# One DMA for each transfer of an FFT filter stage: real and imaginary rows side by side, the filter whole in SBUF

**Profiler page.** One profiled execution on the slowest core, in us unless ns is written; L12 is line 12 of the kernel. 1 busy time (PEld: TensorE's weight loads), 2 busy tenths in 40 slices (PEclk: granted clock), 3 DMA queues, 4 the chain that ended last, 5 costly groups with the idle time before them and its releaser, 6 DMA issues.

```text
span 1289.0 us, 13794 instructions
## 1 busy us (share of the span) xinstructions
PE 1226.2 (95%) x5272; PEld 977.0 (76%) x5272; DVE 751.9 (58%) x1134; ACT 335.8 (26%) x576; POOL 163.9 (13%) x106
## 2 busy tenths in 40 slices
PE   4748899999999999999999999999999999999998
PEld 1216578887787678788988898888888888889887
DVE  0566943755765774575564564664664663664665
ACT  4561221225324422322122122121121121121222
POOL 3338930101200300100100100100100100100000
PEclk8797999999999999999999999999999999999999
DMA  8984650003301500100001000001001000000000
GB/s 248 180 237 147 200 144 17 1 17 85 94 1 54 140 12 17 47 1 17 17 1 34 1 1 31 1 1 34 1 1 34 1 1 17 1 1 17 1 17 15
DMA packets 38594, 60.67 MB, mean 47 GB/s; under 512 B 4352, under 2 KB 25920, under 8 KB 38528
## 3 DMA queue, kind: packets, MB, share of 16 engines
q1 hardware_dynamic: 36384, 52.71, 15.5%
q0 software_dynamic: 1872, 6.82, 1.7%
q10 hardware_dynamic: 272, 0.26, 0.1%
HBM read 41.02 MB, written 18.74 MB: 46 GB/s over the span
## 4 chain that ended last, share of the span: by engine, by line
PE 89%; DMA 5%; DVE 2%; SPq 1%; ACT 1%; issue 1%; DVEq 0%; ACTq 0%
PE pre L880 16%; PE pre L882 16%; PE pre L881 16%; PE acc L880 12%; PE acc L882 11%; PE acc L881 11%; DMA filt<-filt_dram 2%; PE acc L865 2%; DMA x<-x_dram 1%; PE acc L858 1%; PE acc L844 1%; PE pre L826 1%; DMA b_in<-a_scratch 1%; ACT filt L632 1%; DVE gl L772 1%
## 5 line engine op out<-in xcount | busy, mean ns | idle before, releaser
L765 DVE TENSOR_TENSOR sig<-sig,pre 128x512 f32<-128x512 f32 (+1 forms) x336 | 227.0, 676 | 402.4 <-PE pre L882 278.0
L665 ACT ACTIVATE sig<-pre 128x512 f32<-128x512 f32 (+1 forms) x336 | 197.9, 589 | 791.3 <-PE pre L882 728.4
L772 DVE TENSOR_TENSOR gl<-sig,gh 128x512 fp32r<-128x512 f32 (+1 forms) x336 | 269.3, 801 | 11.6
L880 PE MATMUL pre<-xh,w1h 128*128 128x512 f32 (+1 forms) x576 | 233.7, 406 | 1.4 <-DVE xl L758 1.4
L881 PE MATMUL pre<-xl,w1h 128*128 128x512 f32 (+1 forms) x576 | 225.3, 391 | 0.0
L882 PE MATMUL pre<-xh,w1l 128*128 128x512 f32 (+1 forms) x576 | 225.3, 391 | 0.0
L770 DVE CAST gh<-sig 128x512 fp32r<-128x512 f32 (+1 forms) x336 | 164.8, 490 | 34.7 <-DVE sig L765 0.5
L880 PE MATMUL acc<-gh,w2h 128*128 128x512 f32 (+1 forms) x384 | 148.4, 386 | 4.1 <-DVE gl L772 3.4
L880 PE MATMUL pre<-yh,w2h 128*128 128x512 f32 (+1 forms) x384 | 148.9, 388 | 0.0
L882 PE MATMUL pre<-yh,w2l 128*128 128x512 f32 (+1 forms) x384 | 148.1, 386 | 0.0
L881 PE MATMUL acc<-gl,w2h 128*128 128x512 f32 (+1 forms) x384 | 148.0, 385 | 0.0
(11 more groups left out here) (62 smaller groups left out, 1046.1 us busy)
## 6 DMA issues: line engine op xcount, KB each, us to landing
w_stage<-w_dram POOLq DMA_DIRECT2D x13, 512.0 KB, 4.4
d_in<-c_scratch SPq DMA_DIRECT2D x24, 256.0 KB, 4.1
filt<-filt_dram SPq DMA_DIRECT2D x30, 192.0 KB, 3.6
filt<-filt_dram SPq DMA_DIRECT2D x14, 384.0 KB, 11.3
out_dram<-y_out SPq DMA_DIRECT2D x10, 512.0 KB, 2.8
x_sb<-x_dram SPq DMA_DIRECT2D x6, 512.0 KB, 7.1
a_scratch<-a_out SPq DMA_DIRECT2D x12, 256.0 KB, 4.0
b_in<-a_scratch SPq DMA_DIRECT2D x32, 96.0 KB, 2.2
```

Of the source, the lines that this page charges most:

```text
L665: nc.scalar.activation(sig[:, n % 2, 0:w], pre[:, bank, 0:w], ACT.Sigmoid, scale=scale).then_inc(sig_ready, 1)
L765: nc.vector.tensor_tensor(sig[:, slot, 0:w], sig[:, slot, 0:w], pre[:, other, 0:w], ALU.mult).then_inc(gated_ready, 1)
L772: nc.vector.tensor_tensor(gl[:, ring, 0:w], sig[:, slot, 0:w], gh[:, ring, 0:w].bitcast(F32), ALU.subtract).then_inc(split_ready, 1)
L880: nc.tensor.matmul(dst, wh, h, start=start, stop=False)
```

**Timings so far.**

- time, median of 3 (lowest, highest): 1292.99 us (1291.78, 1295.68)
- the profiled execution: 1290.81 us
- its span: 1289.0 us
- PE busy: 1226.2 us, 95%
- DVE busy: 751.9 us, 58%
- ACT busy: 335.8 us, 26%
- GpSimd busy: 163.9 us, 13%
- moved by DMA: 60.67 MB, mean 47 GB/s
- first matmul of the layers: at 105.79 us

**Task.**

```python
X = np.fft.rfft(x, axis=1)
Y = X * (filt_r + 1j * filt_i)[None]
y = np.fft.irfft(Y, n=3008, axis=1)            # (2, 3008, 256)
x = y.reshape(6016, 256)
x = (sigmoid(x @ w_gate) * (x @ w_val)) @ w_out      # d_ff 1536
h = x @ w_in                                         # d_ff 2048
out = (h * sigmoid(1.702 * h)) @ w2_out
```

**Change tried.** The scratch arrays are stored as 32 slots of 96 rows, real rows and imaginary rows of one frequency side by side. Slot 0 holds the two purely real frequencies, 0 and 32. So the rows of B's input are 96 contiguous ones, where they were two blocks of 48 at partitions 0 and 64. Each load or store that was two DMAs over 48 or 64 partitions is one over 96 to 128. B's product still has its halves at partitions 0 and 64; there the filter and sign arrays come from the host with 112 rows, the 16 between being copies, so that one DMA fills them (7.57 MB in place of 6.49 MB for a sequence). The filter of the first sequence lies whole in SBUF, in four pieces, in place of a ring of three; the room comes from the later weight pieces, which now share it. The output of C of the first sequence is whole in SBUF too. ScalarE applies signs in one instruction a frequency, not two. Two of the four early weight pieces are split by GpSimd ahead of its other work, and DVE splits two. D's first tile is loaded part by part behind each store, in 10 parts. Two frequencies of unit 0 take two small matmuls each in B and C, with matrices of their own. The first layer's first matmuls wait for one half of the input at a time.

```diff
-    a_dram = nc.dram_tensor("a_scratch", (BATCH, N1, N2P, CG), F32)
-    c_dram = nc.dram_tensor("c_scratch", (BATCH, N1, N2P, CG), F32)
+    a_dram = nc.dram_tensor("a_scratch", (BATCH, KK, RI, CG), F32)
+    c_dram = nc.dram_tensor("c_scratch", (BATCH, KK, RI, CG), F32)
...
+        filt0 = at("filt0", [2, K1, CG])
...
             def store_a(j):
                 sp.wait_ge(a_evac, 2 * (j + 1))
-                for h in range(2):
-                    sp.dma_start(a_dram[0, :, h * H2 + 4 * j:h * H2 + 4 * j + 4, :],
-                                 a0_out[h * N1:(h + 1) * N1, 4 * j:4 * j + 4, :]).then_inc(a0_stored, 16)
+                sp.dma_start(by_slot(a_dram, 0)[:, 4 * j:4 * j + 4, :], a0_out[:, 4 * j:4 * j + 4, :]
+                             ).then_inc(a0_stored, 16)
+            def load_filt(i):
+                lo, hi = FILT_PIECES[i]          # (0, 5), (5, 13), (13, 21), (21, 32)
+                for first, end in [(lo, hi), (K1 - 1, K1)] if i == 0 else [(lo, hi)]:
+                    sp.dma_start(filt0[0:RR, :, first:end, :], filt_in[0, 0:RR, :, first:end, :]
+                                 ).then_inc(f0_loaded[i], 16)
             def load_b(p):
...
-                for r in range(2):
-                    sp.dma_start(b0_in[r * IM:r * IM + N2P, lo + 1:hi + 1, :],
-                                 a_dram[0, r * (K1 - 1) + lo:r * (K1 - 1) + hi, :, :].rearrange("k n c -> n k c")
-                                 ).then_inc(b0_loaded[p], 16)
+                sp.dma_start(b0_in[0:RI, lo:hi, :], a_dram[0, lo:hi, :, :].rearrange("k n c -> n k c")
+                             ).then_inc(b0_loaded[p], 16)
...
+            def load_d0(p):
+                lo, hi = slots_of_part(p)
+                sp.wait_ge(c0_stored[p], 16)
+                sp.dma_start(d_in[4 * lo:4 * hi, :, :], by_slot(c_dram, 0)[4 * lo:4 * hi, 0:D_PAIRS, :]
+                             ).then_inc(d0_loaded, 16)
...
             for j in range(A_UNITS // 2):
                 load_x(j)
-            sp.wait_ge(cleared0, 2)
-            for j in range(A_UNITS // 2):
-                store_a(j)
-                if j == 1:
-                    load_filt(0)
-                if j == 3:
-                    load_filt(1)
-            load_b(0)
-            load_b(1)
-            load_filt(2)
-            load_b(2)
-            load_b(3)
-            for p in range(PARTS):
-                if p + RING_P < PARTS:
-                    load_filt(p + RING_P)
-                if p + 4 < PARTS:
-                    load_b(p + 4)
-                if p == PARTS - RING_P:
-                    load_w1(0)
-                    load_w1(1)
-                if p == PARTS - 1:
-                    store_c(p - 1)
-                    load_w1(2)
-                elif p:
-                    store_c(p - 1)
-            store_c(PARTS - 1)
-            load_w1(3)
-            load_d(0)
+            load_filt(0)
+            load_w1(0)
+            store_a(0)
+            load_filt(1)
+            store_a(1)
+            store_a(2)
+            load_w1(1)
+            store_a(3)
+            store_a(4)
+            load_filt(2)
+            store_a(5)
+            for p in range(3):
+                load_b(p)
+            load_filt(3)
+            for p in range(3, len(PARTS)):
+                load_b(p)
+            for p in range(len(PARTS)):
+                if p in (3, 4):
+                    load_w1(W1_EARLY + p - 3)
+                store_c(p)
+                if p:
+                    load_d0(p - 1)
+            load_d0(len(PARTS) - 1)
...
             def store_a1(q):
                 sp.wait_ge(a_evac, A_UNITS + q + 1)
-                for h in range(2):
-                    sp.dma_start(a_dram[1, :, h * H2 + 2 * q:h * H2 + 2 * q + 2, :],
-                                 a1_out[h * N1:(h + 1) * N1, q % 2, :, :]).then_inc(a1_stored[q % 2], 16)
+                sp.dma_start(by_slot(a_dram, 1)[:, 2 * q:2 * q + 2, :], a1_out[:, q % 2, :, :]
+                             ).then_inc(a1_stored[q % 2], 16)
...
             def sign_filter(b, u):
...
                 for i, k in enumerate(frequencies(u)):
-                    cols = tile[:, i * CG:(i + 1) * CG]
-                    for lo, hi in ((0, N2P), (IM, RR)):
-                        nc.scalar.mul(cols[lo:hi], cols[lo:hi], sign[lo:hi, k:k + 1]).then_inc(signed, 1)
+                    nc.scalar.mul(tile[0:RR, i, :], tile[0:RR, i, :], sign[0:RR, k:k + 1]).then_inc(signed, 1)
...
-            for i in range(W1_FIRST):
+            for i in range(W1_EARLY, W1_FIRST):
                 split_w1(i)
...
-                rows = N2P if u == 0 else RR
-                nc.tensor.matmul(ps, mat_b[0:rows], b_tile(b, u)[0:rows], start=True, stop=True).then_inc(b_done, 1)
+                tile = b_tile(b, u)
+                if u == 0:
+                    nc.tensor.matmul(ps[:, 0:CG], mat_b[0:ROWS], tile[0:ROWS], start=True, stop=True)
+                    mm = nc.tensor.matmul(ps[:, CG:2 * CG], mat_b1, tile[0:RI], start=True, stop=True)
+                else:
+                    mm = nc.tensor.matmul(ps, mat_b, tile[0:RI], start=True, stop=True)
+                mm.then_inc(b_done, 1)
```

More of the change, by code:

```diff
@@ L22 @@
 C = BATCH * CG
+N2, N2P = 63, 64
 R2 = 2 * N2P
-IM = 64
-RR = IM + N2P
+RI = 2 * ROWS
+IM = N2P
+RR = IM + ROWS
 A_UNITS = H2 // 2
 UNITS = 17
-PARTS = 9
-RING_P = 3
+FILT_PIECES = [(0, 5), (5, 13), (13, 21), (21, K1 - 1)]
+RING_M = 2
 TOKENS = BATCH * SEQ
@@ L56, in frequencies, with slots_of, slots_of_part @@
     return [k for k in (2 * u - 1, 2 * u) if k < K1 - 1]
-def part_of(u):
[L60 to L69, removed]
+def slots_of(u):
+    return (0, 1) if u == 0 else (frequencies(u)[0], frequencies(u)[-1] + 1)
+PARTS = [(0,), (1, 2), (3, 4), (5, 6), (7, 8), (9, 10), (11, 12), (13, 14), (15,), (16,)]
+def slots_of_part(p):
+    return slots_of(PARTS[p][0])[0], slots_of(PARTS[p][-1])[1]
@@ L72, in fourier_constants, with filt_piece @@
+def part_of(u):
+    return next(p for p, units in enumerate(PARTS) if u in units)
+def filt_piece(u):
+    return next(i for i, (lo, hi) in enumerate(FILT_PIECES) if u == 0 or lo <= frequencies(u)[-1] < hi)
 def fourier_constants():
-    n1, n2 = np.arange(N1), np.arange(N2)
+    n1, n2 = np.arange(N1), np.arange(NF)
     a1 = 2 * np.pi * np.outer(n1, np.arange(K1)) / N1
-    a2 = 2 * np.pi * np.outer(n2, n2) / N2
-    forward = np.concatenate([np.cos(a1), -np.sin(a1)[:, 1:K1 - 1]], axis=1)
-    mat_a = np.zeros((P, P))
@@ L89, in fourier_constants @@
-    mat_d = np.zeros((P, P))
-    for h in range(2):
-        mat_d[h * N1:(h + 1) * N1, h * N1:(h + 1) * N1] = back
-    return np.concatenate([mat_a, mat_b, mat_c, mat_d], axis=1).astype(np.float32)
+    a2 = 2 * np.pi * np.outer(n2, n2) / NF
+    cos1, sin1 = np.cos(a1), np.sin(a1)
+    weight = np.full(K1, 2.0 / SEQ)
+    weight[0] = weight[K1 - 1] = 1.0 / SEQ
+    forward, back = np.zeros((N1, N1)), np.zeros((N1, N1))
+    forward[:, 0], forward[:, 1] = cos1[:, 0], cos1[:, K1 - 1]
+    back[0], back[1] = weight[0] * cos1[:, 0], weight[K1 - 1] * cos1[:, K1 - 1]
@@ new lines, in fourier_constants @@
+    for k in range(1, KK):
+        forward[:, 2 * k], forward[:, 2 * k + 1] = cos1[:, k], -sin1[:, k]
+        back[2 * k], back[2 * k + 1] = weight[k] * cos1[:, k], -weight[k] * sin1[:, k]
+    mat_a, mat_d = np.zeros((P, P)), np.zeros((P, P))
+    for h in range(2):
+        mat_a[h * N1:(h + 1) * N1, h::2] = forward
+        mat_d[h::2, h * N1:(h + 1) * N1] = back
+    mat_b, mat_b1 = np.zeros((P, RR)), np.zeros((P, RR))
+    mat_c, mat_c0, mat_c1 = (np.zeros((P, RI)) for _ in range(3))
+    cos2, sin2 = np.cos(a2), np.sin(a2)
@@ L233, in columns_of @@
+        c0_out = at("c0_out", [KK, CG])
+        m1_0, m2_0 = at("m1_0", [RING_M, 2 * CG]), at("m2_0", [RING_M, 2 * CG])
+        y_0 = at("y_0", [RING_M, 2 * CG])
         def columns_of(u):
             return len(frequencies(u)) * CG
-        def place_in_part(u):
-            return 2 if u and u % 2 == 0 else 0
         def b_tile(b, u):
[L240 to L243, removed]
+            lo, hi = slots_of(u)
+            tile = b1_in[:, u % 2, 0:hi - lo, :] if b else b0_in[:, lo:hi, :]
+            return tile.rearrange("p k c -> p (k c)")
@@ L245, in filt_tile @@
         def filt_tile(b, u, which):
             if b:
[L247 to L251, removed]
+                return filt1[:, u % 2, which, 0:len(frequencies(u)), :]
+            if u == 0:
+                return filt0[:, which, 0:K1:K1 - 1, :]
+            return filt0[:, which, frequencies(u)[0]:frequencies(u)[-1] + 1, :]
@@ L253, in ring_tile, with by_k1 @@
         def ring_tile(b, u, tiles):
-            return tiles[b][:, 0 if b else u % 2, 0:columns_of(u)]
+            return tiles[b][:, 0 if b else u % RING_M, 0:columns_of(u)]
+        def by_k1(tile):
+            return tile.rearrange("p (k c) -> p k c", c=CG)
         def c_tile(b, u):
[L257 to L262, removed]
+            lo, hi = slots_of(u)
```

(52 more changed lines are left out.)

249 lines of the change are left out of this document (113 added, 136 removed).

**Predicted.** The opening was taken as bound by transfers, the 1183 us behind it by PE. Layers starting 6 to 7 us earlier, plus 1 us in tile 0, gave 1286 us, range 1279 to 1293.

**Effect.** Run time went down by 1.2%.

| | before | after |
|---|---|---|
| median (lowest, highest) | 1292.87 us (1291.78, 1295.68), 4 runs | 1276.81 us (1275.97, 1278.83), 4 runs |
| ratio, 95% interval | | 0.9879 (0.9863 to 0.9895) |
| span of the profiled execution | 1289.0 us | 1275.6 us |
| first matmul of the layers | 105.79 us | 102.50 us |

A forecast was written before the change was run, and what follows sets the result against it.

The forecast's parts named there:

- The 1183 us behind the opening stay nearly as they are: Everything after the layers' first matmul at 105.79 us: bound by PE, 1183 us, to stay nearly unchanged.
- Stage B (the 47-point transform) was to start 11 us later: Opening: about 9.2 MB ahead of A's last store at 270 GB/s take 34 us, so B starts near 52 us.
- The products of B's output with the filter: Opening, on DVE: 17 units of three 0.68 us products, 35 us without the filter ring wait, ending near 88 to 90 us.
- The layers were to start at 99 us: End of opening: last small store and load 5 us, D and split 5 us, so layers start 6 to 7 us earlier.
- One more us in tile 0 from fewer stores: Tile 0: the second store of each A unit goes, 0.60 us of issue, worth another 1 us.
- The way to the other side: Opening: bytes set the end, B starts past 55 us, layers at 112 us, 1299 us in all; chance of slower 0.11.

**Why the prediction was right about the side and wrong about the size.**

The change made the kernel 16.1 us faster, and the main cause is one that the prediction didn't have. Moving the first layer's weights in SBUF put them at the same address modulo 256 bytes as the operand that streams through TensorE against them. The 216 matmuls of a tile in that layer then start every 227.1 ns, not every 233.3. With that alone (64 bytes of padding in the kernel before) the kernel took 1282.0 us, 11.5 us less than 1293.5. The restructured transfers and all else are the other 4.6 us. The converse agrees: the changed kernel with that one distance set to 128 bytes took 1287.7 us, 5 us less than the kernel before. So most of the gain isn't what the prediction argued for: its 1286 us has the right side for a reason that was worth less than it said, and a cause that it had at nothing did the rest.

- "The 1183 us behind the opening stay nearly as they are": this is the step that failed. A whole tile far behind the change went from 95.84 to 94.31 us. The prediction read the diff for its transfers and left out that it moves every tensor in SBUF. The profile before had the sign of it: two groups of matmuls of one shape, 397 ns in the first layer and 390 in the second.
- Stage B (the 47-point transform) was to start 11 us later, at 52 us and not at 40.5. Its first matmul started at 45.3 us, and before at 32.2: the 40.5 was the end of a later load. So B came 13.1 us later. The forecast had the bytes ahead of it at 270 GB/s; they went at up to 354 from 24 to 34 us.
- The products of B's output with the filter were to end at 88 to 90 us, as before: 52 us and 35 us of work without a wait. They ended at 88.5, but by two misses that cancel. They began at 47.7 us, and DVE's 34.4 us of work had 5.0 us of waits in it. Before, the same work took 53.9 us, not 48. The idea was right that the products would no longer wait for the filter, and that this would pay for the late start.
- The layers were to start at 99 us, 6 to 7 us earlier: measured 102.5, 3.3 earlier. The last store of stage C (47-point back) and the load of stage D (64-point back, the last before the layers) end at 98.9, 10 us behind the products, where 5 had been put; D and the split took 3.6 us for 5. Even of the 3.3 us only 1.4 are left when D of tile 1 starts.
- What the wide transfers are worth was hidden in that small number. Cutting them in two again moved the start of the layers by 15.9 us, 14.2 of it by the filter alone: with a DMA over 64 or 48 partitions 197 GB/s moved, with one over 112 it was 354, with the DMA engines equally busy. The same number of DMAs over 112 partitions cost nothing (1275.1 us). The rest of the new opening spent 12.6 us of this again. 5.0 of them are shown to be the new order, which puts two filter pieces ahead of the last store of A: with these pieces behind the first parts of B the layers start at 97.5 us and the kernel takes 1268.8 us. The others weren't taken apart.
- One more us in tile 0 from fewer stores: not resolved. PE's waits for x fell from 5.0 to 2.6 us, but this stretch differs by up to 5 us between executions of code that is the same there.
- What gave time back: the layers start while GpSimd still splits weights. DVE's first two casts of tile 0 take 2.5 and 1.9 us, where they took 0.47 and 0.69 before, and PE's waits for DVE's splits rose from 3.4 to 6.8 us in all. And at the layer boundaries of tiles 1 and 2 a wait of 1.83 us (before 1.71) was followed by a fall of TensorE's clock to 0.5, 1.6 to 1.7 us each time. Moving the second sequence's products away from there gave 7.3 us in the changed kernel (1269.5 us), and 3.6 us by the ratio in the kernel before, where the clock hadn't fallen.

The way to the other side, that bytes set the end and the layers start at 112 us, didn't come; with narrow DMAs the start was later still (118.4 us), and the kernel took 1292.5 us with the faster first layer in it.

Open: which part of TensorE or SBUF makes the distance modulo 256 count. With both kinds of moving operand of the layer (x and the gated one) at the same distance, 0 was fast (227 ns), and -64 and 128 slow (232.4 to 233.4). Where the two kinds differed, no simple rule came out: x at a distance of 0 beside a gated operand at +64 took 229.5 ns and the other 231.5, and with x at -64 the gated one at +64 took 229.5. Whether the distance to what other engines read and write at the time plays a part wasn't tried. Nor is it known what decides on a fall of the clock: of the 20 waits of 1.81 to 1.84 us in these runs ten were followed by one, of the six of 1.71 to 1.74 us none.

**What to carry to other kernels.**

When a diff moves tensors in SBUF, compare the mean time of matmuls of one shape before and after, and in one kernel between layers; where they differ, try weights and all moving operands of a layer at the same address modulo 256. Let every large load cover (nearly) all partitions; one DMA or two made no difference here. A transfer that is made faster still costs its place in the queue: what the next stage waits for goes first.

**What the runs showed of the hardware.**

- Time from start to start of 128x512 fp32r matmuls at full clock: 227 ns where weights and all moving operands of the layer lie at the same address modulo 256, 232.4 to 233.4 ns where all are at a distance of -64 or all at 128. Over this kernel's first layer that is 11 us of 1293.
- The same filter by as many DMAs, from 24 to 34 us: 353 GB/s with 112 partitions each, 197 with 64 and 48, at a busy share of the DMA engines of 1.02 and 0.99. The busy share doesn't show the loss.
- DVE's cast of 128x512 took 0.43 us alone and 2.68 us while GpSimd ran an elementwise instruction.
- Pauses of TensorE of 1.81 to 1.84 us in a full stretch were followed by a fall of its clock to 0.5 (1.2 GHz) in ten of 20 cases, at a cost of 1.6 to 1.7 us; six pauses of 1.71 to 1.74 us were followed by none.
